# A narrow path for blocks with an empty second tile, and the weights split in two blocks, in a two-mixture kernel

### What does this kernel compute?

```python
e_idx = np.argmax(logits, axis=1)
...
for e in range(E):
    mask = e_idx == e
    ...
    h = np.maximum(x[mask] @ w1[e], 0.0)     # 256 -> 1024
    ye = h @ w2[e]                           # 1024 -> 256
    out[mask] = gate_w[mask, None] * eom[mask, e, None] * ye
```

### Which lines change?

A block with an empty second tile gets a path of its own, in which the first product has 128 moving columns. In `down` of the second mixture the second tile, or its stand-in, now comes first and the first tile last, and ScalarE's copies out follow that order. The pieces of the weights are split four to a block in the first two blocks of an expert, in the second mixture; the first mixture keeps two in four. VectorE and ScalarE still work on all 256 columns of a chunk.

```diff
@@ moe_loops
-                                 (lambda: split_if(lambda: split(i, 2, PIECES // 2))))
+                                 (lambda: split_if(lambda: split(i, 4, PIECES // 4))))
                         if piece:
                             def rest():
-                                with eng.If(blocks < PIECES // 2):
-                                    with eng.Fori(0, PIECES // 2) as i:
+                                with eng.If(blocks < PIECES // 4):
+                                    with eng.Fori(0, PIECES // 4) as i:
                                         with eng.If(i >= blocks):
-                                            for j in range(2):
-                                                piece(following, 1 - ws, i * 2 + j)
+                                            for j in range(4):
+                                                piece(following, 1 - ws, i * 4 + j)
@@ ScalarE, second
-                for s in range(NB):
-                    act.wait_ge(m2["z"], g * NB + (NB + s + 1))
+                for p, s in ((0, 1), (1, 0)):
+                    act.wait_ge(m2["z"], g * NB + (NB + p + 1))
@@ TensorE
-            def hidden(m, g, ws, ks):
+            def hidden(m, g, ws, ks, cols=NB * P):
...
-                            last = nc.tensor.matmul(h_ps[k % HB][:, 0:NB * P], w1_of(w, ws, h, k), xs[:, h, :],
+                            last = nc.tensor.matmul(h_ps[k % HB][:, 0:cols], w1_of(w, ws, h, k), xs[:, h, 0:cols],
...
-            def down(m, g, ws, tiles=range(NB)):
-                for s in tiles:
+            def down(m, g, ws, tiles=((0, 0), (1, 1))):
+                for p, s in tiles:
-                    pe.wait_ge(m["zev"], g * NB + (s + 1))
+                    pe.wait_ge(m["zev"], g * NB + (p + 1))
                     for k in range(FC):
-                        if s == 0:
+                        if p == 0 or len(tiles) == 1:
                             pe.wait_ge(m["hev"], g * FC + (k + 1 + HB))
...
             def second(g, ws, split):
                 pe.wait_ge(m2["xlo"], g + 1)
-                hidden(m2, g, ws, range(FC))
-                turn_rows(m2, g + 1)
                 i, full = split()
-                down(m2, g, ws, [0])
                 with pe.If(i < full):
-                    down(m2, g, ws, [1])
+                    hidden(m2, g, ws, range(FC))
+                    turn_rows(m2, g + 1)
+                    down(m2, g, ws, [(0, 1)])
                     pe.sem_inc(s_free, 1)
                 with pe.If(i >= full):
-                    pe.wait_ge(m2["zev"], g * NB + 2)
+                    hidden(m2, g, ws, range(FC), P)
+                    turn_rows(m2, g + 1)
+                    pe.wait_ge(m2["zev"], g * NB + 1)
                     nc.tensor.matmul(z_ps[1][:, 0:D], ones_bf[:], worse_bf[:, 0:D // E, :].rearrange("p t e -> p (t e)"),
                                      start=True, stop=True).then_inc(m2["z"], 1)
                     pe.sem_inc(s_free, 1)
+                down(m2, g, ws, [(1, 0)])
```

### What did one profiled run look like?

One profiled execution on the slowest core, in us unless ns is written; L12 is line 12 of the kernel. 1 busy time (PEld: TensorE's weight loads), 2 busy tenths in 40 slices (PEclk: granted clock), 3 DMA queues, 4 the chain that ended last, 5 costly groups with the idle time before them and its releaser, 6 DMA issues.

```text
span 1373.4 us, 34667 instructions
## 1 busy us (share of the span) xinstructions
PE 1222.9 (89%) x10168; PEld 1202.2 (88%) x10169; DVE 809.4 (59%) x2523; ACT 556.0 (40%) x1378; POOL 426.0 (31%) x511
## 2 busy tenths in 40 slices
PE   6895553889999999999999977899999999999996
PEld 6885442879999999999999967899999999999996
DVE  7997777946666766667676663343433444443332
ACT  3443222035435534444454323354444545544442
POOL 1002000014343343443433432233333433333333
PEclk9996566579999999999999987899999999999998
DMA  8994100001221212131312131213131123211111
GB/s 254 294 293 142 61 0 0 0 24 46 93 88 62 96 46 92 46 107 31 107 42 96 46 100 47 96 48 105 40 108 43 56 85 103 101 46 40 46 46 39
DMA packets 72452, 110.50 MB, mean 80 GB/s; under 512 B 10447, under 2 KB 57298, under 8 KB 72435
## 3 DMA queue, kind: packets, MB, share of 16 engines
q1 hardware_dynamic: 43090, 54.82, 12.0%
q0 software_dynamic: 18624, 44.60, 10.8%
q10 hardware_dynamic: 10720, 10.88, 2.6%
HBM read 78.34 MB, written 33.37 MB: 81 GB/s over the span
## 4 chain that ended last, share of the span: by engine, by line
PE 78%; DVE 10%; issue 7%; DMA 3%; POOL 1%; ACT 1%; DVEq 1%; ACTq 0%; POOLq 0%; SPq 0%
PE wide L957 31%; PE bank L945 26%; PE wide_a L945 9%; PE bank L936 3%; PE bank L922 3%; PE wide_a L974 2%; DVE state L1102 2%; DVE feed L1089 1%; DVE x_in L1149 1%; PE wide_a L967 1%; DMA z_list<-z_i,place_i 1%; DMA z_rows<-z 1%; DVE worse_bf L1142 1%; DVE best L1141 1%; DVE sig L1175 1%
## 5 line engine op out<-in xcount | busy, mean ns | idle before, releaser
L1378 DVE SCALAR_TENSOR_TENSOR h_lo<-bank,h_hi 128x256 fp32r<-128x256 f32 x510 | 207.9, 423 | 383.9 <-ACT h_hi L707 372.7
L957 PE MATMUL wide<-w_hi,h_hi 128*128 128x256 f32 x1304 | 369.1, 283 | 0.0
L957 PE MATMUL wide<-w_lo,h_hi 128*128 128x256 f32 x1304 | 361.7, 277 | 0.0
L957 PE MATMUL wide<-w_hi,h_lo 128*128 128x256 f32 x1304 | 361.6, 277 | 0.0
L945 PE MATMUL bank<-x_hi,w_hi 128*128 128x256 f32 x1020 | 295.0, 289 | 20.1 <-issue 16.7
L945 PE MATMUL bank<-x_hi,w_lo 128*128 128x256 f32 x1020 | 287.4, 282 | 0.0
L945 PE MATMUL bank<-x_lo,w_hi 128*128 128x256 f32 x1020 | 287.2, 282 | 0.0
L707 ACT ACTIVATE h_hi<-bank 128x256 fp32r<-128x256 f32 x510 | 190.8, 383 | 209.5 <-PE bank L945 193.8
L957 PEld LDWEIGHTS wide<-w_hi,h_lo 128*128 128x128 f32 x1304 | 245.8, 189 | 0.0
L957 PEld LDWEIGHTS wide<-w_lo,h_hi 128*128 128x128 f32 x1304 | 245.4, 188 | 0.0
L957 PEld LDWEIGHTS wide<-w_hi,h_hi 128*128 128x128 f32 x1304 | 245.0, 188 | 0.0
(11 more groups left out here) (222 smaller groups left out, 1964.4 us busy)
## 6 DMA issues: line engine op xcount, KB each, us to landing
w_raw<-in_moe_w_dram SPq DMA_DIRECT2D x32, 1024.0 KB, 7.5
z_rows<-z POOLq DMA_DIRECT2D x40, 260.0 KB, 2.8
f_in<-in_f_logit_dram SPq DMA_DIRECT2D x19, 512.0 KB, 5.3
x_in<-in_x_dram SPq DMA_DIRECT2D x19, 512.0 KB, 5.9
y_rows<-y_tok ACTq DMA_DIRECT2D x19, 512.0 KB, 3.7
rows<-z_rows,idx POOLq DMA_INDIRECT x92
out_dram<-o_rows,token_id POOLq DMA_INDIRECT x90, 2.5
rows<-y_rows,idx POOLq DMA_INDIRECT x82
```

What stands on the lines that cost most here:

```text
L957: last = nc.tensor.matmul(z_ps[s][:, 0:D], hs[:, k, s * P:(s + 1) * P], w2_of(w, ws, k), start=(k == 0 and n == 0), stop=(k == FC - 1 and ...
L1378: v.scalar_tensor_tensor(out=h_lo[:, k, :], in0=h_ps[k % HB][:, 0:NB * P], scalar=0.0, in1=h_hi[:, k, :].bitcast(F32), op0=ALU.max, op1=AL ...
```

### How long did it take before?

| | |
|---|---|
| Time, median of 3 (lowest to highest) | 1374.75 us (1374.24 to 1374.98) |
| Profiled execution, its span | 1375.08 us, 1373.4 us |
| TensorE busy | 1222.9 us (89% of the span) |
| VectorE, ScalarE, GpSimd busy | 809.4, 556.0, 426.0 us |
| Mean granted TensorE clock | 0.924 of full speed |
| Second mixture (840 us to the end): TensorE busy | 504.27 of 533.00 us |

### Faster or slower?

Run time went down by 0.74%.

The kernel after took 1365.28 us (median of 5, 1362.74 to 1366.74) where the kernel before took 1374.24 us (median of 5 beside it, 1372.36 to 1374.98). The ratio of the runs is 0.9926 (the two medians alone give 0.9935), 95% interval 0.9911 to 0.9941: faster by 0.6 to 0.9%. The profiled execution of after took 1363.5 us, its span 1361.9 us.

What follows compares the result with a forecast made beforehand. The prediction took the kernel to be bound by TensorE where the change acts. 4.6 us (pause) + 1.5 (clock) + 2 (narrow matmuls) = 8 us gave 1366.5 us, in a range of 1357 to 1381.

Steps and rivals of the forecast that it cites:

- The first change of expert: Second mixture, weights split in two blocks: TensorE's 6.6 us pause falls to 2.0, 4.6 us back, plus 1 to 2 of clock.
- Elsewhere the boundary stays as it is: Other changes of expert in the second mixture, one of which cost 1.96 us: no gain, the pause being issue.
- the order of tiles moves nothing: Second mixture, second tile or its stand-in put first: no effect on the time.
- The 128 columns: Narrow path in 7 blocks, 336 matmuls: 1.7 us gained by the transposes' spacing, taken as 2 us; 19 us doubted.
- The other side: Narrow matmuls cost more than wide ones: at double spacing 38 us more, ending at 1407 us; chance of slower 0.24.
- The longer jump over the unused path: Jump over the path not taken in a block: should fit under the queued matmuls.
- The sum: Whole kernel: 4.6 us of pause, 1.5 of clock and 2 from narrow matmuls make 8 us, so 1366.5 us.

### Why was the prediction right in the sum and wrong in its parts?

**The main cause.** The kernel became 9.0 us faster because TensorE's pauses at the changes of expert became shorter: they sum to 8.3 us instead of 16.7 us in the second mixture, and three blocks behind them run at a granted clock of 1.00 in their first 5.5 us in place of 0.50, 0.69 and 0.69. Two parts of the change make it. The early split of the weights cuts the first pause from 6.6 us to 1.2 us alone and to 0.99 us with the rest of the change; the order of tiles cuts the six others from 10.1 to 7.3 us. The early split pays part of its gain back in 4.1 us of waits for gathered rows. Put in one after the other, the order of tiles brought the median from 1373.24 us to 1369.47, the path with 128 columns to 1368.05 and the early split to 1365.28 (measured apart from these, beside 1374.24 us for before); alone, on the kernel before, the early split brought nothing that can be measured.

**The first change of expert: right, and sized too small.** The prediction gave it 4.6 us of pause and 1 to 2 us of clock. The trace shows 8.0 us over the two blocks, 5.3 in the pause's block and 2.6 in the block behind it, whose clock had been 0.50 in its first 5.5 us. The prediction left 2.0 us of the pause standing, where 0.99 remained, and gave the clock less than the 2.1 us that 18 matmuls alone had lost there (4.20 us against 2.12). TensorE no longer waits there for the low part of the weights.

**What the early split gives back: not foreseen.** With the early split alone the kernel took 1373.42 us where before took 1373.24 us, no gain that can be measured (ratio 0.9994, 0.9975 to 1.0014), though its first pause was down to 1.21 us. The weights' next load starts when the last piece is split. That is now in an expert's second block, and the load runs beside the gather of the rows that TensorE transposes in the third block. In the timeline of after (start us, us, engine, line):

```profile
1064.91 1.14 POOL L571 DMA_INDIRECT rows<-z_rows,idx  x1 [0.90 <-POOL idx L567]
1066.01 0.37 SPq L424 DMA_DIRECT2D w_raw<-in_moe_w_dram  x1
1066.36 0.97 POOL L571 DMA_INDIRECT rows<-z_rows,idx  x1 [0.30 <-issue]
1066.47 0.42 SPq L426 DMA_DIRECT2D w_raw<-in_moe_w_dram  x1
...
1073.84 0.66 PE L936 MATMUL bank<-ident,rows 128*128 128x128 f32 x4 [1.07 <-DMA rows<-z_rows,idx]
```

The two loads go out on either side of the second gather, and the transposes of its rows begin 7.5 us after that gather began, having waited 1.07 us. With the loads cut to a quarter the waits for rows vanish: with the early split alone the kernel then took 1367.46 us, 7.4 us under before (0.9948, 0.9928 to 0.9969), and with the whole change 1358.83 us. So the load's traffic takes the gain away, but the waits are not all of it. In the two traces of the early split alone the second mixture took 3.4 and 6.3 us longer than in the trace with light loads; the waits for rows are 3.6 and 2.9 us, and in the second trace two blocks at a granted clock of 0.69 are another 2.9 us. Whether the traffic has a part in that clock is not shown.

How the load delays the gather is seen in the packets. The packets of GpSimd's queue, q0, which carries the gathers, stop at 1068.06 us and go on at 1071.10 us; between these times the load's queue, q1, ran alone. The DMA queues of after from 1068.5 to 1070.8 us (packets, MB, share of 16 engines):

```profile
q1 hardware_dynamic: 222, 0.87, 97.0%
```

From 1071.10 us on the packets of both queues ran together. The page DMA: Bandwidth & Descriptors of the Trainium skill says, under Queues, rings and completion order, that each DMA engine takes turns between the queues it has work for, packet by packet. The trace agrees only from 1071.10 us on; whether the gather had packets ready in the 3 us before that it does not show.

The kernel before had the same load beside a gather, but in an expert's fourth block, which here was its last:

```profile
1095.55 0.37 SPq L424 DMA_DIRECT2D w_raw<-in_moe_w_dram  x1
...
1095.65 1.00 POOL L571 DMA_INDIRECT rows<-z_rows,idx  x1 [0.90 <-POOL idx L567]
1096.01 0.42 SPq L426 DMA_DIRECT2D w_raw<-in_moe_w_dram  x1
1096.96 0.97 POOL L571 DMA_INDIRECT rows<-z_rows,idx  x1 [0.30 <-issue]
```

There the next use of the rows came 7.73 us after that second gather began (at 1104.69 us), with no wait, because the pause of 1.92 us and a slowed block lay between. The updates of the gather's semaphore in the traces tell when the rows had landed: 5.9 us after the second gather began in before, 7.4 us in after, 0.05 us ahead of the transposes. Over the whole second mixture of after, second gathers with no load beside them landed in a median of 2.8 us, the six beside the loads in 6.0 to 7.8 us (5.6 to 6.0 us in before), and with the loads cut to a quarter in 3.7 to 4.5 us. So the load slowed the gather in before too, somewhat less, and TensorE came later.

**"Elsewhere the boundary stays as it is" and "the order of tiles moves nothing": the step that failed.** With the new order of tiles alone the kernel took 1369.47 us, 3.8 us under before (0.9975, 0.9965 to 0.9986). Its six later pauses sum to 7.1 us where before has 10.1 us, and the granted clock behind each of them is 1.00, where two of the six had 0.69 before. The code shows what moved: before, both branches and the stand-in lay between the last product's matmuls and the next expert's register loads; now they lie ahead of 24 matmuls that are still queued, about 2.7 us of work. That it is these branches which cost the half microsecond is argued from the code; that the order does it is measured. The prediction put this idle time down to "issue" and left it, where issue is just what the place of a branch can change. What remains of the pauses, 0.9 to 1.5 us each, no run here took apart.

**The 128 columns: right that they are worth little.** The prediction took 2 us for 336 matmuls from the spacing of the transposes. A narrow matmul follows the last in 0.111 us where a wide one takes 0.113 us: 48 x 0.0027 = 0.13 us a block, 0.9 us over seven. Put on top of the new order, the path with 128 columns took off 1.4 us between the medians. In those two traces the matmuls of the seven blocks account for 1.0 us of it, but the six pauses behind such blocks came out 0.7 us longer (7.8 us against 7.1), so that the rest is not explained. The reason that the prediction gave, a weight load of 128 columns for every matmul, fits the records: weight loads take 502 of 533 us in the second mixture of before. The page TensorE: Matmul & The Clock Gate of the Trainium skill gives, under LDWEIGHTS (loading the stationary operand), the time of a weight load in nanoseconds as its columns divided by 1.2. An estimate from that is 107 ns for 128 columns, near the 111 ns from start to start here. Its 81 ns for streams of matmuls with 128 moving columns, under Back-to-back issue gap, was not seen in this type. That the weight load sets the floor was not tried by itself.

**The other side.** A narrow matmul at double the price of a wide one, the way in which the time would have become longer, was ruled out by the 0.111 us. The longer jump over the unused path cost nothing to be seen: full blocks of after run 11.34 us, as before.

**The sum.** 8 us were forecast and 9.0 measured, but as 4.6 + 1.5 + 2, where the two traces have 8.0 at the first change, 3.7 at the blocks with an empty tile, 4.4 in the blocks behind the other changes, and 4.1 lost to waits. Gains that were too small or put at nothing and a loss that was missed made up for each other, so that the closeness of the sum is in part luck.

**Left open.** What brings the low clock behind a pause of 1.9 us. The same kernel, the split alone, had two blocks at 0.69 in one execution and none in another, 5.5 us apart, with pauses of the same length. It came with the load running (before) and without it (that execution). Of twelve pauses of 1.8 to 2.0 us in four traces (before, the split alone twice, and the split alone with light loads) four had the low clock behind them; behind the 41 pauses of 0.9 to 1.5 us at changes of expert in all eight traces it was not seen once. That the shorter pauses keep the clock up is thus likely, but not shown to be the cause. So the 3.4 us that the trace of after gained there are no fixed price of before: they depend on how often the clock falls, which a few traces do not tell. The light loads may matter too: four executions of the early split alone with light loads lie within 1.1 us, with pauses of 1.9 us, where ten with whole loads spread over 10.8 us.

### What carries over to other kernels?

An "issue" pause can be shortened without less work: here an order that puts two branches and a small matmul ahead of 24 queued matmuls, instead of behind the last of them, took about half a microsecond off each of six pauses. Look for what lies between the last queued instruction and the next wait. When work is done earlier, ask what its end sets off: here the next load of weights, which then ran beside a gather that had no slack. Halving a matmul's moving columns need not halve its price: here it went from 0.113 to 0.111 us, with a weight load for every matmul.

### What did the hardware show unasked?

At a granted clock of 1.00 some full blocks took up to 11.85 us where others took 11.34 us. In after the three behind the first change of expert took 11.85, 11.75 and 11.56 us. The second of them and a block soon after, in the windows of after:

```profile
885.60:897.40 11.80, 11.80 (x103) 11.80 (x102) 6.54 (x14) 6.87 (x17) 4.61 (x6) 1.00 0.17 47
909.00:920.30 11.30, 11.30 (x102) 11.30 (x102) 4.06 (x10) 4.90 (x13) 4.20 (x5) 1.00 0.15 47
```

The matmuls were 0.118 us apart in place of 0.113 us, with all engines going on. A pause is not always followed by it, nor is it needed: behind four later pauses of after the second block already took 11.34 us, and three blocks from 988.2 us on took 11.54, 11.75 and 11.56 us with no pause ahead of them. The last expert, for which no weights are split, shows it as well (11.85, 11.75, 11.56 us in before), so that the split is not needed for it; what its cause is was not tried.
